# Rational-gate stages in wide VectorE operations: four tiles at a time in place of two, one convolution tap and one copy on ScalarE, and a new order of calls

### What does this kernel compute?

```python
def _moe_ref(x, w_gate, w_val, w_out):            # d_ff 1536
    gate = 1.0 / (1.0 + np.exp(-(x @ w_gate)))
    val = x @ w_val
    return gate * val @ w_out

def _moe2_ref(x, w_in, w_out, a, b):              # d_ff 2048
    h = x @ w_in
    P = a[0] + a[1] * h + a[2] * h**2 + a[3] * h**3
    Q = 1.0 + np.abs(b[0]) * np.abs(h) + np.abs(b[1]) * h**2
    return (P / (Q + 1e-06)) @ w_out
```

### Which lines change?

- `high_fraction`, `product` and `rest` of the two pairs of a window become one operation of 2048 columns each (`wide_high`, `wide_product`, `wide_rest`) in the common body. Each signals both pairs at its end. In the chunks outside the common body, and in the drain, the pairs stay apart.
- The factor |b1| moves into ScalarE's square (as the square of the root of |b1| times h); the root is worked out once on VectorE, in 11 operations on one column. VectorE's denominator then adds the 1 + eps, so that the logarithm needs no bias, and the product is a plain multiplication. The six `raise_denominator` calls of the drain go.
- The first tap of the convolution, a scaled copy, is done by ScalarE.
- The tail of x1 is needed in both halves of the partitions. VectorE summed it twice; now it sums it once and ScalarE copies it.
- The order of calls changes on TensorE, VectorE and ScalarE, and a little on GpSimd; the sigmoid and logarithm tables are still each loaded four times in a body.

```diff
 def square(i, w, p):
-    nc.scalar.activation(h, h, ACT.Square).then_inc(square_done, 1)
+    nc.scalar.activation(h, h, ACT.Square, scale=root_b[:]).then_inc(square_done, 1)
 def log(i, w, p):
-    nc.scalar.activation(ring(seed, j), ring(denom, j), ACT.Ln, bias=1.0 + RATIONAL_EPS).then_inc(log_done, 1)
+    nc.scalar.activation(ring(seed, j), ring(denom, j), ACT.Ln).then_inc(log_done, 1)
+def first_tap(chunk):                                  # ScalarE
+    act.wait_ge(x_in, 16 * (chunk + 1))
+    act.wait_ge(x0_main_low, chunk)
+    after(act, tail_in, 64 * (chunk - 1))
+    nc.scalar.activation(conv[:], x_raw[:, :, 0:HALF], ACT.Copy, scale=tap_w[:, 0:1]).then_inc(conv_step, 1)
+def double_x1_tail(i):                                 # ScalarE
+    act.wait_ge(x1_tail_summed, 2 * i - 1)
+    nc.scalar.activation(tail_twice[tail:P], tail_twice[0:tail], ACT.Copy).then_inc(x1_tail_summed, 1)
 def sum_x1_tail(i):                                    # VectorE
-    for copy in range(2):
-        nc.vector.tensor_tensor(tail_twice[copy * tail:(copy + 1) * tail], acc1_tail[tail:P],
-                                tail_part[tail:P], ALU.add).then_inc(x1_tail_summed, 1)
+    nc.vector.tensor_tensor(tail_twice[0:tail], acc1_tail[tail:P], tail_part[tail:P],
+                            ALU.add).then_inc(x1_tail_summed, 1)
 def denominator(i, w, p):                              # VectorE
-    nc.vector.scalar_tensor_tensor(den, pair_banks(i, w, p), abs_b[:, 1:2], ring(seed, j),
-                                   ALU.mult, ALU.add).then_inc(denom_done, 1)
+    nc.vector.scalar_tensor_tensor(den, ring(seed, j), 1.0 + RATIONAL_EPS, pair_banks(i, w, p),
+                                   ALU.add, ALU.add).then_inc(denom_done, 1)
 def product(i, w, p):
-    nc.vector.scalar_tensor_tensor(den, den, 1.0 + RATIONAL_EPS, ring(frac_high, j, 2, HIGH_RING).bitcast(F32),
-                                   ALU.add, ALU.mult).then_inc(product_done, 1)
+    nc.vector.tensor_tensor(den, den, ring(frac_high, j, 2, HIGH_RING).bitcast(F32), ALU.mult).then_inc(product_done, 1)
+def wide_high(i, w):
+    count, j = pair_of(i, w, 1)
+    dve.wait_ge(seed_done, count)
+    dve.wait_ge(numer_done, count)
+    after(dve, down2_done, 2 * (count - HIGH_RING))
+    nc.vector.scalar_tensor_tensor(ring(frac_high, j - 2, 4, HIGH_RING), ring(numer, j - 2, 4), coef[:, 0:1],
+                                   ring(seed, j - 2, 4), ALU.add, ALU.mult).then_inc(frac_high_done, 2)
+def wide_product(i, w):
+    dve.wait_ge(frac_high_done, count)
+    nc.vector.tensor_tensor(den, den, ring(frac_high, j - 2, 4, HIGH_RING).bitcast(F32),
+                            ALU.mult).then_inc(product_done, 2)
+def wide_rest(i, w):
+    dve.wait_ge(product_done, count)
+    nc.vector.scalar_tensor_tensor(den, ring(numer, j - 2, 4), coef[:, 0:1], den,
+                                   ALU.add, ALU.subtract).then_inc(rest_done, 2)
 # VectorE, one window of the common body
-                high_fraction(i, 0, 0)
-                conv_tap(i + 1, 0)
+                conv_tap(i + 1, 1)
                 quadratic(i, 1, 0)
                 cubic(i, 1, 0)
                 quadratic(i, 1, 1)
                 denominator(i, 1, 0)
                 cubic(i, 1, 1)
-                high_fraction(i, 0, 1)
+                wide_high(i, 0)
                 denominator(i, 1, 1)
-                product(i, 0, 0)
-                conv_tap(i + 1, 1)
-                rest(i, 0, 0)
-                product(i, 0, 1)
+                wide_product(i, 0)
+                wide_rest(i, 0)
                 gate(i, 1, 0)
                 gate(i, 1, 1)
+                conv_tap(i + 1, 2)
                 gate(i, 1, 2)
-                conv_tap(i + 1, 2)
-                rest(i, 0, 1)
```

More of the change, by code:

```diff
@@ L35 @@
 WARM_UPS = 5
+ROOT_ROUNDS = 3
+ROOT_STEPS = 2 + 3 * ROOT_ROUNDS
+ROOT_GUESS = 0x1FBD1DF5
 UP_TILES = H_TILES + 2 * G_TILES
@@ L164, in build, with double_first_tail @@
         tap_diag = gated[:].rearrange("p b n -> p (b n)")[:, 0:taps * P].rearrange("p (k n) -> p k n", k=taps)
-        def double_first_tail(copy_part, half):
+        def double_first_tail(eng, copy_part, half):
+            eng.wait_ge(conv0_tail_done, 1)
             for copy in range(2):
@@ L770, in round_x0_tail @@
                 if is_chunk(i):
+                    if isinstance(i, int) and i == 0:
+                        act.wait_ge(tail0_copied, 4)
                     after(act, tail_in, 64 * i)
@@ L858, in square @@
                     h = pair_banks(i, w, p)
[L859 removed]
+                    if isinstance(count, int) and count == 1:
+                        act.wait_ge(root_step, ROOT_STEPS)
+                    nc.scalar.activation(h, h, ACT.Square, scale=root_b[:]).then_inc(square_done, 1)
             def log(i, w, p):
@@ L973, in _ @@
             sigmoid(1, 2, 1)
-            square(1, 2, 0)
+            magnitude(1, 2, 1)
             sigmoid(1, 2, 2)
+            slope(1, 2, 1)
+            log_table()
             round_gated(1, 2, 0)
-            log_table()
             log(1, 2, 0)
+            square(1, 2, 1)
             round_gated(1, 2, 1)
             exp(1, 2, 0)
-            magnitude(1, 2, 1)
-            slope(1, 2, 1)
+            slope(1, 3, 0)
             magnitude(1, 3, 0)
-            slope(1, 3, 0)
-            square(1, 2, 1)
-            round_gated(1, 2, 2)
[L987 to L991, removed]
+            log(1, 2, 1)
+            exp(1, 2, 1)
+            slope(1, 3, 1)
+            square(1, 3, 0)
+            magnitude(1, 3, 1)
+            round_gated(1, 2, 2)
             log(1, 3, 0)
@@ L1002, in chunk @@
                 exp(i - 1, 3, 0)
+                exp(i - 1, 3, 1)
+                slope(i, 0, 0)
+                magnitude(i, 0, 0)
+                round_x0_main(i)
+                slope(i, 0, 1)
                 round_gated(i - 1, 3, 0)
-                exp(i - 1, 3, 1)
                 round_gated(i - 1, 3, 1)
                 round_x0_tail(i)
-                slope(i, 0, 0)
-                magnitude(i, 0, 0)
-                slope(i, 0, 1)
+                magnitude(i, 0, 1)
                 round_gated(i - 1, 3, 2)
-                magnitude(i, 0, 1)
-                round_x0_main(i)
                 square(i, 0, 0)
+                sigmoid_table()
                 square(i, 0, 1)
-                log(i, 0, 0)
[L1016 to L1023, removed]
+                copy_x1_part(i)
+                sigmoid(i, 0, 0)
+                double_x1_tail(i)
+                round_x1_main(i)
+                sigmoid(i, 0, 1)
+                round_x1_tail(i)
+                sigmoid(i, 0, 2)
+                log_table()
+                log(i, 0, 0)
+                first_tap(i + 1)
+                exp(i, 0, 0)
                 round_gated(i, 0, 0)
-                exp(i, 0, 0)
                 round_gated(i, 0, 1)
-                log(i, 0, 1)
                 slope(i, 1, 0)
@@ L1094, in _ @@
             square(*late(-2))
-            log(*late(-2))
             round_x1_main(chunks)
             copy_x1_part(chunks)
+            double_x1_tail(chunks)
+            round_x1_tail(chunks)
+            log(*late(-2))
             square(*late(-1))
             exp(*late(-2))
-            round_x1_tail(chunks)
+            magnitude(*late(0))
+            slope(*late(0))
             log(*late(-1))
             exp(*late(-1))
-            magnitude(*late(0))
-            slope(*late(0))
             slope_minus(*late(1))
@@ L1443, in last_low, with root_denominator @@
                                         ALU.mult).then_inc(last_low_done, 1)
+            def root_denominator():
+                b = abs_b[:, 1:2]
+                dve.wait_ge(soft_act, 2)
+                nc.vector.tensor_single_scalar(root_work[:].bitcast(U32), b.bitcast(U32), 1,
+                                               ALU.logical_shift_right).then_inc(root_step, 1)
+                dve.wait_ge(root_step, 1)
+                nc.vector.tensor_single_scalar(root_b[:].bitcast(U32), root_work[:].bitcast(U32), ROOT_GUESS,
+                                               ALU.add).then_inc(root_step, 1)
+                for n in range(ROOT_ROUNDS):
+                    dve.wait_ge(root_step, 2 + 3 * n)
+                    nc.vector.reciprocal(root_work[:], root_b[:]).then_inc(root_step, 1)
+                    dve.wait_ge(root_step, 3 + 3 * n)
+                    nc.vector.scalar_tensor_tensor(root_work[:], root_work[:], b, root_b[:],
+                                                   ALU.mult, ALU.add).then_inc(root_step, 1)
+                    dve.wait_ge(root_step, 4 + 3 * n)
+                    nc.vector.tensor_scalar(root_b[:], root_work[:], 0.5, None, ALU.mult).then_inc(root_step, 1)
             def copy_last_out():
@@ L1525, in _ @@
             high_fraction(1, 1, 0)
+            denominator(1, 2, 0)
+            high_fraction(1, 1, 1)
+            conv_tap(2, 6)
             product(1, 1, 0)
```

(72 more changed lines are left out.)

293 lines of the change are left out of this document (141 added, 152 removed).

### What does the profiler show before the change?

The page is one execution under the profiler, slowest core; times in us unless marked ns, Lnnn a source line. Parts: engine busy times, 40 slices in busy tenths (PEclk is TensorE's granted clock), DMA queues, the critical chain, the costliest instruction groups (busy, mean ns, idle before and its releaser), DMA issues. The chain is left out here.

```text
span 1296.8 us, 16898 instructions
## 1 busy us (share of the span) xinstructions
PE 1249.4 (96%) x5452; PEld 1011.5 (78%) x5452; DVE 1240.6 (96%) x1188; ACT 1101.5 (85%) x1281; POOL 656.2 (51%) x340
## 2 busy tenths in 40 slices
PE   8989999999999999999999999999999999999888
PEld 6777788887878878888887878888888887878642
DVE  7879999999999999999999999999999999999997
ACT  6588888988988988898988988888898988989784
POOL 2525455455455546455555455545455545554442
PEclk9999999999999999999999999999999999999899
DMA  9000000000100000000000100000000000000100
GB/s 230 23 1 21 1 13 21 10 24 0 33 0 12 21 8 25 0 16 17 12 21 0 33 0 12 21 8 25 0 18 14 12 21 0 20 1 13 37 13 12
DMA packets 17592, 24.84 MB, mean 19 GB/s; under 512 B 2336, under 2 KB 11680, under 8 KB 17568
## 3 DMA queue, kind: packets, MB, share of 16 engines
q1 hardware_dynamic: 15648, 22.47, 6.2%
q10 hardware_dynamic: 1920, 2.07, 0.7%
HBM read 14.31 MB, written 6.29 MB: 16 GB/s over the span
## 5 line engine op out<-in xcount | busy, mean ns | idle before, releaser
L1180 POOL TENSOR_TENSOR frac_low<-denom,seed 128x1024 fp32r<-128x1024 f32 x121 | 357.5, 2955 | 521.0 <-DVE denom L1434 521.0
L1171 POOL TENSOR_TENSOR gated_low<-gated,gated_high 128x512 fp32r<-128x512 f32 x192 | 263.0, 1386 | 75.0 <-ACT gated_high L821 75.0
L419 PE MATMUL up_ps<-x_high,up_high 128*128 128x512 f32 x637 | 253.5, 398 | 22.4 <-DVE denom L1361 9.3
L420 PE MATMUL up_ps<-x_high,up_low 128*128 128x512 f32 x637 | 241.9, 380 | 0.0
L421 PE MATMUL up_ps<-x_low,up_high 128*128 128x512 f32 x637 | 241.9, 380 | 0.0
L422 PE MATMUL up_ps<-x_tail_high,up_tail 128*128 128x512 f32 x637 | 241.9, 380 | 0.0
L423 PE MATMUL up_ps<-x_tail_low,up_tail 128*128 128x512 f32 x637 | 241.7, 379 | 0.0
L832 ACT ACTIVATE seed<-up_ps,coef 128x1024 f32<-128x1024 f32 x128 | 142.2, 1111 | 50.3 <-POOL frac_low L1180 30.0
L419 PEld LDWEIGHTS up_ps<-x_high,up_high 128*128 128x128 f32 x637 | 120.3, 189 | 79.3 <-DVE denom L1361 41.6
L1371 DVE TENSOR_TENSOR numer<-up_ps,numer 128x1024 f32<-128x1024 f32 x128 | 156.1, 1219 | 24.2 <-ACT seed L832 18.8
L859 ACT ACTIVATE up_ps<-up_ps 128x1024 f32<-128x1024 f32 x128 | 129.3, 1010 | 56.6 <-DVE numer L1379 51.2
(11 more groups left out here) (117 smaller groups left out, 2303.1 us busy)
## 6 DMA issues: line engine op xcount, KB each, us to landing
x_raw<-x_chunks SPq DMA_DIRECT2D x16, 393.0 KB, 3.1
out_chunks<-out_main SPq DMA_DIRECT2D x16, 256.0 KB, 2.0
tail_twice<-conv SPq DMA_DIRECT2D x60, 64.0 KB, 2.0
out_chunks<-tail_part SPq DMA_DIRECT2D x16, 128.0 KB, 2.3
numer<-w_out SPq DMA_DIRECT2D x1, 1536.0 KB, 9.5
seed<-w_out ACTq DMA_DIRECT2D x1, 1152.0 KB, 13.6
denom<-w_in SPq DMA_DIRECT2D x2, 512.0 KB, 4.7
gated<-w_out SPq DMA_DIRECT2D x4, 192.0 KB, 3.0
```

The lines of the kernel that those rows point to most:

```text
L419: nc.tensor.matmul(acc, up_high[:, cols], alternate(x["high"][:]), start=True, stop=False)
L420: nc.tensor.matmul(acc, up_low[:, cols], alternate(x["high"][:]), start=False, stop=False)
L1171: nc.gpsimd.tensor_tensor(gated_low[:, b], gated[:, b], gated_high[:, b], ALU.subtract).then_inc(gated_low_done, 1)
L1180: nc.gpsimd.tensor_tensor(ring(frac_low, j, 2, LOW_RING), ring(denom, j), ring(seed, j), ALU.mult).then_inc(frac_low_done, 1)
```

### How fast was the old version?

| what | value |
| --- | --- |
| device time, median of 3 runs | 1298.23 us (1298.22 to 1298.29) |
| profiled execution: its time / its span | 1298.82 us / 1296.8 us |
| granted TensorE clock, mean | 0.997 of full |
| TensorE matmul busy (PE) | 1249.4 us, 96% of the span, 5452 matmuls |
| VectorE busy (DVE) | 1240.6 us, 96%, 1188 instructions |
| ScalarE busy (ACT) | 1101.5 us, 85%, 1281 instructions |
| GpSimd busy (POOL) | 656.2 us, 51%, 340 instructions |

### What happened to the run time?

Slower: a run takes 1.8% more time than it did.

The changed kernel takes 1320.79 us (1320.13 to 1321.57, 4 runs) against 1298.22 us (1297.51 to 1298.29, 4 runs): a ratio of 1.0175, with a 95% interval of 1.0158 to 1.0193. It is slower by 22.6 us, where 37 us less were forecast.

A forecast was written before the change was run, and what follows sets the result against it. The prediction took VectorE to bound the common body, at 75.63 of 77 us busy. From 1298 us it took 35 us for 14 bodies and 3 for the drain, and added 1 for the root: about 1261 us, range 1248 to 1281.

The forecast's parts named there:

- VectorE sets the pace: Common body: VectorE, busy 75.63 of 77 us, bounds it; first tap, second tail sum and twelve operations fewer save 2.8 us, net 2.5.
- The estimate for twelve operations fewer: VectorE in the common body: a fixed part of 0.05 to 0.12 us per operation, so twelve fewer save about 1.2 us.
- the body falls by this saving: Common body: net 2.5 us less, to about 75.1 us, still above TensorE's 73.4; 35 us over 14 bodies.
- a directly dependent pair: VectorE in the body: product and rest follow each other directly, each dependent pair starting about 0.1 us later; 0.3 us given back.
- ScalarE has room: Common body: ScalarE, busy 67.51 of 77 us, takes on about 1.5 us and has room, yet becomes tighter.
- The strongest way to the other side: Body: wide high parts delay low parts and followers; 1.0 us lost per window, body 79 us, kernel 1318; slower chance 0.07.
- The drain: After the bodies: without six raised denominators of about 1 us each on ScalarE, 3 us less.
- The start: Before the bodies: the root costs 1 to 2 us once, mostly hidden; counted as 1 us more.

### Why was the prediction wrong?

The kernel is 22.6 us slower because VectorE loses more time between and inside its operations than the change takes out of its work. In a body its own work fell by 2.9 us (75.1 to 72.2), and its losses grew by 4.8 us. Operations that read two tiles from SBUF, the taps here, now fall on operations of GpSimd more often and wait for them, which the profile records as longer operations ("port stalls", 1.5 us a body before and 3.8 now). And it idles 3.6 us a body in place of 1.1, mostly waiting for ScalarE's magnitude. With one SBUF input in the taps, and so without their stalls, the changed kernel took 1306.5 us in place of 1320.8: these stalls are 14.3 of the 22.6 us.

The order of calls carries a price of its own. With every operation as in the kernel before but for the factor, and narrow pairs at the places of the wide ones, the new order took 1396.3 us, and the old order 1297.7 us: 98.6 us, with port stalls of 6.9 us a body against 1.6 and idle time of 3.1 us against 1.0. From there, wide operations and the moved tap and copy win 75.5 us back, which leaves the measured 1320.8 us. This split isn't the only one, as the parts depend on each other. The moved work saves 33.7 us in the new order and costs 24.4 us in the old one, and wide operations need the new order (1548.6 us in the old one, with the moved work). So it is shown that order and operations together lose the time, and not that the order alone adds 22.6 us.

- That VectorE sets the pace, and that its work shrinks by 2.5 to 2.8 us a body: right, and well sized. Its own work fell from 75.1 to 72.2 us, 2.9 us. The estimate for twelve operations fewer, 1.2 us, was met: taking them apart again in the new order added 1.2 us of own work.
- That the body falls by this saving, to 75.1 us: wrong, and this is the step that failed. It took VectorE's idle time of 1.1 us as all that it loses, and let it stay so under another order. The body rose from 77.6 to 79.6 us.
- That a directly dependent pair costs 0.1 us more was the only price put on the new order. On the same narrow operations the new order cost 84.95 less 77.43, 7.5 us a body. For wide pairs with the moved work it has no price that could be measured alone, since the old order is far worse for them.
- That ScalarE has room for 1.5 us, at 67.5 busy of 77 us: wrong in place. With only the factor, the tap and the copy moved, and the old order, the kernel took 1322.1 us, and with the factor alone 1297.7. So 1.6 us off VectorE cost 24.4 us in all, because the copy and the tap stand ahead of x1's high part and of the magnitude, for which VectorE then waits up to 1.8 us.
- The strongest way to the other side, 1318 us by waits that travel over GpSimd, the ring, the magnitude and the quadratic: its time came out 3 us from the measured one, and that is in good part luck. The last link is there: VectorE's wait for the magnitude grew from 13.6 to 36.9 us over 928 us. The first links are not: the magnitude waited 5.4 us for GpSimd's low parts, where the kernel before had 25.4, and 14.3 of the 22.6 us were stalls of the taps, which this way did not have. Nor were the wide operations a loss in the new order; with them taken apart there the kernel took 49.9 us more. In the old order it is the mechanism in full: wide operations there brought the kernel from 1322.1 to 1548.6 us.
- The drain was forecast 3 us shorter, for six raised denominators fewer: wrong. The last body and the drain together got 0.7 to 3.0 us longer, by which operation one counts from. With the factor alone moved, which takes the six out and leaves the order, the time from the last tail sum to the end grew too, from 153.9 to 156.4 us. The start, put at 1 us more, got 4.3 to 6.5 us shorter.
- Port stalls were not in the prediction. The rows of the kernel before had them: a median of 1.28 us and a longest of 1.85 us for a high part, while operations that read PSUM stayed within 0.02 us of each other. Without the taps' stalls (one SBUF input, the sum of the taps left out) the kernel is still 8 us above the kernel before, and VectorE idles 6.2 us a body: the waits on the other engines are the rest.

Open is which calls of the new order do it. With TensorE's old body the changed kernel took 1402.5 us, and with ScalarE's tap and one of VectorE's moved later 1355.5 us, so the orders of the engines only work as a set, and no set was found in which the 2.9 us come out. Longer waits of TensorE can also cost clock: in the kernel with the two taps moved, bodies at full clock were 81.2 to 81.4 us and bodies with a stretch at half clock 82.5 to 83.9 us. In the changed kernel this is under 2 us in all.

### What carries over to other kernels?

Price a change of order by itself: work taken off the busiest engine counts only if the orders of the other engines still deliver in time, and an engine with spare time in the sum may have none ahead of the operation that others wait for. Where VectorE and GpSimd both work, look at the lengths of VectorE's operations by line, not only at its gaps: an operation with two SBUF inputs that is longer than its shortest was, in these runs, waiting. Keep such operations away from GpSimd's, and fill those times with operations that read PSUM.

### What did the runs show of the hardware?

- VectorE's waits for the port shared with GpSimd are recorded as busy time. In the changed kernel taps of 1.00 us have a median of 1.65 us and a longest of 2.25, and no idle time stands before them; the profile's summary shows VectorE 93% busy.
- The wait goes by the operation's inputs: the same tap with one SBUF input took 1.005 us in all 70 cases, most of them beside an operation of GpSimd, and the kernel before has it in its first tap (1.001 to 1.006 us) beside its others (1.004 to 1.356 us). The Trainium skill, "SBUF — State Buffer", section "Who interferes with whom", says that an instruction with at most one SBUF input doesn't contend outside the 2-port modes; the trace agrees.
- Two operations of each engine can alternate on the port, so that both lose: two taps of 1.92 us took 5.27 us beside two low parts that took 5.41 and not 4.76.
- GpSimd loses in the same way: beside a wide high part, which was never lengthened, its low part of a gate tile took 3.19 us in place of 1.28.
- Behind a wait of 2.88 us on TensorE the granted clock was 0.50 (the level of 1.2 GHz): 14 matmuls took 6.10 us, where 26 took 5.20 us at full clock.
- A VectorE operation of 2048 columns starts the next one 2.26 us later, against 2 x 1.20 us for two of 1024: only 0.14 us for an operation saved.
